# One-core attention and two MLPs: flag and shared columns on GpSimd, branches at the flag, the first sum of a block split one step ahead, TensorE's general path first

### What is the reference?

```python
def _attn_ref(q, k, v, n_global, n_local):
    scores = scale * np.matmul(q, k.transpose(0, 1, 3, 2))
    rel = pos[:, None] - pos[None, :]
    is_global = pos[None, :] < int(n_global)
    is_local = (rel >= 0) & (rel < int(n_local))
    keep = is_global | is_local
    dist = np.where(is_global & ~is_local, float(n_local), np.abs(rel).astype(np.float32))
    scores = np.where(keep, scores - slopes * dist, -1000000000.0)
    a = softmax(scores)          # with 1e-09 added to the sum
    return np.matmul(a, v)       # (2, 8, 768, 64), then x is (1536, 512)

def _moe_ref(x, w_in, w_out):    # w_in 512 x 2048, w_out 2048 x 512
    h = x @ w_in
    return np.maximum(0.01 * h, h) @ w_out

def _moe2_ref(x, w_in, w_out, a, b):
    h = x @ w_in
    P = a[0] + a[1] * h + a[2] * h**2 + a[3] * h**3
    Q = 1.0 + np.abs(b[0]) * np.abs(h) + np.abs(b[1]) * h**2
    return (P / (Q + 1e-06)) @ w_out
```

### Which lines change?

- The flag is computed by GpSimd with three instructions as soon as the counts are there; VectorE, which did it behind the near distances, no longer does.
- VectorE, GpSimd and ScalarE branch as soon as the flag is there. The near tables, and items 0 and 1 on VectorE, stand behind the branch now. TensorE branches after the scores of items 0 and 1, those of 2 and 3 stand behind it, and its filler products are 3 and 3 where they were 2 and 2.
- The distances of the 32 shared columns are computed by GpSimd behind its near tables instead of by VectorE in turn 2.
- On GpSimd the high part of the first weight slice moves from turn 2 to turn 1, the low part from turn 4 to turn 2.
- At a block's end in the first MLP the first of the four sums is split one step earlier, at the end of step `n - 1`; the second and third are now split together on VectorE.
- On TensorE the general path stands first in the code and the path taken here second, so that the branch at the start jumps and the end of the path does not.

```diff
@@ -40,7 +40,7 @@
     W = 2 * P
     COUNTS_DONE = 4
     NEAR_DONE = COUNTS_DONE + 4
-    DISTANCES_DONE = NEAR_DONE + 4
+    DISTANCES_DONE = NEAR_DONE + 2
     NEAR_BY_POOL = (0, 2, 4, 6, 7)
     NEAR_BY_ACT = (1, 3, 5)
     FAR_BY_ACT = KD - 1
@@ -198,6 +198,7 @@
         swapped_in = sem("swapped_in")
         flag_done = sem("flag_done")
         coef_done = sem("coef_done")
+        shared_done = sem("shared_done")
         near_by_pool = sem("near_by_pool")
         near_by_act = sem("near_by_act")
         table_done = sem("table_done")
@@ -412,9 +413,6 @@
             with sp.Else():
                 sp.wait_ge(iota_done, 6)
                 sp.wait_ge(setup, NEAR_DONE)
-                sp.wait_ge(near_by_pool, len(NEAR_BY_POOL))
-                sp.wait_ge(near_by_act, len(NEAR_BY_ACT))
-                sp.wait_ge(max_done, 4)
                 load_weights_out(0, 0)
                 load_weights_out(0, 1)
                 for f in range(2, NF):
@@ -544,9 +542,19 @@
                 pool.tensor_scalar(tables[0][:, h], tmp[2][:, 0:P], -SLOPES[h] / SCALE, 1.0,
                                    ALU.mult, ALU.mult).then_inc(near_by_pool, 1)
 
+            def shared_distances():
+
+                shared = slice(P, P + NGLOB)
+                pool.tensor_scalar(tmp[4][:, shared], key[:, shared], count[:, 0:1], BIG,
+                                   ALU.is_ge, ALU.mult).then_inc(shared_done, 1)
+                pool.wait_ge(shared_done, 1)
+                pool.tensor_scalar(tmp[2][:, shared], tmp[4][:, shared], count[:, 1:2], 1.0,
+                                   ALU.max, ALU.mult).then_inc(shared_done, 1)
+
             def far_table(h):
 
                 pool.wait_ge(setup, DISTANCES_DONE)
+                pool.wait_ge(shared_done, 2)
                 pool.tensor_scalar(tables[1][:, h], tmp[2][:, P:3 * P], -SLOPES[h] / SCALE, 1.0,
                                    ALU.mult, ALU.mult).then_inc(last_tables_done, 1)
 
@@ -563,23 +571,32 @@
                     split_v(j)
                     scale_p(j)
 
-            pool.wait_ge(setup, NEAR_DONE)
-            for h in NEAR_BY_POOL:
-                near_table(h)
+            pool.wait_ge(setup, COUNTS_DONE)
+            pool.tensor_scalar(flag_test[:, 0:1], count[:, 1:2], 1.0, 1.0, ALU.is_ge, ALU.mult).then_inc(flag_steps, 1)
+            pool.wait_ge(flag_steps, 1)
+            pool.tensor_scalar(flag_test[:, 1:2], count[:, 1:2], float(REACH), flag_test[:, 0:1],
+                               ALU.is_le, ALU.mult).then_inc(flag_steps, 1)
+            pool.wait_ge(flag_steps, 2)
+            pool.tensor_scalar(flag[:], count[:, 0:1], float(NGLOB), flag_test[:, 1:2],
+                               ALU.is_le, ALU.mult).then_inc(flag_done, 1)
             pool.wait_ge(flag_done, 1)
             fast = pool.value_load(flag[0:1, 0:1], min_val=0, max_val=1)
             with pool.If(fast > 0):
+                pool.wait_ge(setup, NEAR_DONE)
+                for h in NEAR_BY_POOL:
+                    near_table(h)
+                shared_distances()
                 for s in range(AHEAD):
                     if s >= 5:
                         split_early_x(s - 5)
                     scale_p(s)
+                    if s == 1:
+                        high_w_in(0)
                     if s == 2:
-                        high_w_in(0)
+                        low_w_in(0)
                     if s == 3:
                         for h in range(2 * FAR_BY_ACT, H):
                             far_table(h)
-                    if s == 4:
-                        low_w_in(0)
                 split_early_x(FIRST - 1)
                 split_w_in(1)
                 for n in range(1, OVER):
@@ -590,7 +607,7 @@
                 for i in range(2):
                     pool.wait_ge(qk_in[i], 16 * fills(i)[0])
                     pool.wait_ge(v_in_s[i], 16 * fills(i)[1])
-                pool.wait_ge(s_ready, 8)
+                pool.wait_ge(s_ready, 4)
                 pool.iota(cut(2560, S).bitcast(I32), [[-1, S]], base=0, channel_multiplier=1).then_inc(iota_done, 1)
                 pool.iota(cut(3328, S).bitcast(I32), [[1, S]], base=0, channel_multiplier=0).then_inc(iota_done, 1)
                 split_w_in(0)
@@ -784,38 +801,10 @@
             keep_busy(8)
             early_scores(0)
             early_scores(1)
-            keep_busy(2)
-            early_scores(2)
-            early_scores(3)
             pe.wait_ge(flag_done, 1)
-            keep_busy(2)
+            keep_busy(3)
             fast = pe.value_load(flag[0:1, 0:1], min_val=0, max_val=1)
-            with pe.If(fast > 0):
...
-            with pe.Else():
+            with pe.If(fast < 1):
                 gkT = cut(0, S)
                 gv = cut(768, TPB, P)
                 gqT = cut(2304, P)
@@ -852,6 +841,34 @@
                 pe.wait_ge(x_lo_done, 2 * PAIRS + 1)
                 for n in range(OVER):
                     step(n, False)
+            with pe.Else():
+                early_scores(2)
+                early_scores(3)
+                keep_busy(3)
+                for s in range(3, AHEAD):
+                    if s > 3:
+                        early_scores(s)
+                    if 3 < s < 7:
+                        if s > 4:
+                            pe.wait_ge(pt_copied, s - 4)
+                        keep_busy(1, p_bank(s - 3), ident[:])
+                    elif s == 3:
+                        pe.wait_ge(ident_done, 2)
+                    transpose_p(s - 3)
+                    if s >= 4:
+                        early_values(s - 4)
+                transpose_p(AHEAD - 3)
+                early_values(AHEAD - 4)
+                transpose_p(AHEAD - 2)
+                early_values(AHEAD - 3)
+                product_in(0, 0, SPLIT)
+                transpose_p(AHEAD - 1)
+                early_values(AHEAD - 2)
+                product_in(0, SPLIT)
+                early_values(AHEAD - 1)
+                product_in(1)
+                for n in range(2, OVER):
+                    step(n, True)
             for n in range(OVER, 2 * STEPS + LAG):
                 step(n, False)
 
@@ -876,6 +893,7 @@
             def make_tables(hp):
                 for h in (2 * hp, 2 * hp + 1):
                     act.wait_ge(setup, DISTANCES_DONE)
+                    act.wait_ge(shared_done, 2)
                     act.activation(tables[1][:, h], tmp[2][:, P:3 * P], ACT.Copy, scale=-SLOPES[h] / SCALE
                                    ).then_inc(table_done, 1)
 
@@ -1008,7 +1026,7 @@
                 if attend and AHEAD < j < PAIRS:
                     high_q(j)
                 if ends_block(n):
-                    block_end(n, range(KD - 1))
+                    block_end(n, range(1 if n < STEPS else 0, KD - 1))
                 if attend and AHEAD < j <= PAIRS:
                     split_x(j - 1)
                 if ends_block(n):
@@ -1029,6 +1047,8 @@
                     high_k(j + 1)
                 if attend and AHEAD <= j < PAIRS:
                     exps(j)
+                if ends_block(n + 1) and n + 1 < STEPS:
+                    block_end(n + 1, [0])
                 if n < STEPS:
                     high_g(n)
 
@@ -1046,13 +1066,13 @@
             load_keys(0, 0, first_qk_in)
             load_keys(0, 2)
             load_keys(1)
-            act.wait_ge(setup, NEAR_DONE)
-            for h in NEAR_BY_ACT:
-                act.activation(tables[0][:, h], tmp[2][:, 0:P], ACT.Copy, scale=-SLOPES[h] / SCALE
-                               ).then_inc(near_by_act, 1)
             act.wait_ge(flag_done, 1)
             fast = act.value_load(flag[0:1, 0:1], min_val=0, max_val=1)
             with act.If(fast > 0):
+                act.wait_ge(setup, NEAR_DONE)
+                for h in NEAR_BY_ACT:
+                    act.activation(tables[0][:, h], tmp[2][:, 0:P], ACT.Copy, scale=-SLOPES[h] / SCALE
+                                   ).then_inc(near_by_act, 1)
                 for s in range(AHEAD):
                     exps(s)
                     if 1 < s < FAR_BY_ACT + 2:
@@ -1311,11 +1331,9 @@
                 if attend and AHEAD < j < PAIRS:
                     low_q(j)
                 if ends_block(n):
-                    block_end(n, (0, 1))
+                    block_end(n, (1, 2) if n < STEPS else (0, 1, 2))
                 if attend and AHEAD < j <= PAIRS:
                     low_x(j - 1)
-                if ends_block(n):
-                    block_end(n, [2])
                 if attend and AHEAD <= j < PAIRS:
                     negated_scores(j)
                 if ends_block(n):
@@ -1371,7 +1391,7 @@
                 dve.scalar_tensor_tensor(within, others, count[:, 1:2], beyond, ALU.max, ALU.min).then_inc(setup, 1)
                 chain[0] += 1
 
-            reach, shared = slice(P + NGLOB, 3 * P), slice(P, P + NGLOB)
+            reach = slice(P + NGLOB, 3 * P)
 
             def test_reach():
 
@@ -1386,43 +1406,24 @@
```

(23 more changed lines are left out.)

### What did one profiled run look like?

One profiled execution on the slowest core, in us unless ns is written; L12 is line 12 of the kernel. 1 busy time (PEld: TensorE's weight loads), 2 busy tenths in 40 slices (PEclk: granted clock), 3 DMA queues, 4 the chain that ended last, 5 costly groups with the idle time before them and its releaser, 6 DMA issues.

```text
span 619.0 us, 9603 instructions
## 1 busy us (share of the span) xinstructions
PE 609.7 (98%) x3002; PEld 499.2 (81%) x3002; DVE 439.0 (71%) x973; ACT 355.9 (57%) x790; POOL 465.4 (75%) x601
## 2 busy tenths in 40 slices
PE   7999999999999999999999999999999999999997
PEld 5568888888788888888888888888888888888885
DVE  6884775667776776542222399888888888888886
ACT  6753555556655655332212377666776666777665
POOL 5998997888788878866766766766776776676673
PEclk9999999999999999999999999999999999999999
DMA  9848337512121210023322300000010000100001
GB/s 230 198 119 241 103 101 223 148 39 68 35 68 36 74 46 18 6 69 102 99 82 93 103 1 2 0 1 1 1 68 2 1 0 1 68 1 1 2 1 68
DMA packets 63320, 38.97 MB, mean 63 GB/s; under 512 B 8480, under 2 KB 57632, under 8 KB 63264
## 3 DMA queue, kind: packets, MB, share of 16 engines
q1 hardware_dynamic: 61664, 37.51, 21.3%
q10 hardware_dynamic: 1600, 0.79, 0.5%
HBM read 34.08 MB, written 3.15 MB: 60 GB/s over the span
## 4 chain that ended last, share of the span: by engine, by line
PE 86%; POOL 6%; DVE 4%; issue 1%; ACT 1%; DMA 1%; SPq 1%; DVEq 0%; POOLq 0%
PE ps L721 39%; PE ps L752 37%; PE ps L651 3%; PE ps L635 2%; PE ps L664 2%; POOL arena L530 1%; POOL wi_lo L502 1%; PE ps L618 1%; POOL wo_lo L514 1%; PE ps L679 1%; PE ps L677 1%; PE ps L678 1%; POOL v_lo L486 1%; POOL wo_hi L512 1%; DMA counts<-in_sizes_dram 0%
## 5 line engine op out<-in xcount | busy, mean ns | idle before, releaser
L721 PE MATMUL ps<-xT_hi,wi_lo 128*128 128x512 f32 x384 | 152.3, 397 | 0.0
L721 PE MATMUL ps<-xT_hi,wi_hi 128*128 128x512 f32 x384 | 149.9, 390 | 0.3 <-DVE g_lo L1228 0.3
L721 PE MATMUL ps<-xT_lo,wi_hi 128*128 128x512 f32 x384 | 150.1, 391 | 0.0
L502 POOL TENSOR_TENSOR wi_lo<-w_raw,wi_hi 128x512 fp32r<-128x512 f32 x96 | 124.6, 1298 | 8.0
L514 POOL TENSOR_TENSOR wo_lo<-w_raw,wo_hi 128x512 fp32r<-128x512 f32 x94 | 122.2, 1300 | 7.8
L497 POOL TENSOR_SCALAR wi_hi<-w_raw 128x512 fp32r<-128x512 f32 x96 | 59.6, 621 | 48.0 <-PE ps L721 46.4
L512 POOL TENSOR_SCALAR wo_hi<-w_raw 128x512 fp32r<-128x512 f32 x94 | 59.9, 637 | 44.5 <-PE ps L752 44.5
L1228 DVE TENSOR_TENSOR g_lo<-ps,g_hi 128x512 fp32r<-128x512 f32 x92 | 63.2, 687 | 32.2 <-ACT g_hi L967 31.9
L721 PEld LDWEIGHTS ps<-xT_hi,wi_hi 128*128 128x128 f32 x384 | 72.2, 188 | 15.1 <-issue 1.0
L967 ACT ACTIVATE g_hi<-ps 128x512 fp32r<-128x512 f32 x92 | 55.4, 602 | 49.7 <-DVE ps L1220 45.9
L721 PEld LDWEIGHTS ps<-xT_lo,wi_hi 128*128 128x128 f32 x384 | 72.1, 188 | 14.2 <-issue 0.2
(11 more groups left out here) (109 smaller groups left out, 1148.4 us busy)
## 6 DMA issues: line engine op xcount, KB each, us to landing
w_raw<-in_moe_w_in_dram SPq DMA_DIRECT2D x32, 256.0 KB, 3.0
w_raw<-in_moe_w_out_dram SPq DMA_DIRECT2D x32, 256.0 KB, 3.1
arena<-in_k_dram SPq DMA_DIRECT2D x59, 64.0 KB, 2.4
arena<-in_q_dram SPq DMA_DIRECT2D x56, 64.0 KB, 2.4
arena<-in_v_dram SPq DMA_DIRECT2D x12, 256.0 KB, 4.3
out_dram<-arena SPq DMA_DIRECT2D x12, 256.0 KB, 2.2
arena<-in_v_dram SPq DMA_DIRECT2D x10, 192.0 KB, 3.8
arena<-in_k_dram SPq DMA_DIRECT2D x3, 448.0 KB, 5.2
```

The costliest lines, as they stand in the source:

```text
L502: pool.tensor_tensor(wi_lo[:, n % 2], w_raw[:, n % NF, 0:512], wi_hi[:, n % 2].bitcast(F32), ALU.subtract).then_inc(wi_lo_done, 1)
L721: mm = pe.matmul(dst, ws[:, n % 2, w], xs[:, kd, tok], start=i == 0, stop=i == 3 * KD - 1)
```

### How fast was the old version?

| | |
|---|---|
| median of 3 runs | 620.52 us (620.31 to 621.07) |
| the profiled execution's own time | 620.84 us |
| its span in the trace | 619.0 us |
| PE busy | 609.7 us (98%) |
| DVE busy | 439.0 us (71%) |
| ACT busy | 355.9 us (57%) |
| POOL busy | 465.4 us (75%) |
| share of PE in the chain that ended last | 86% |
| granted TensorE clock | 1.00 of full speed |

### What was predicted before the run?

The prediction took TensorE as the bound from about 20 us on, fed at the start by chains on VectorE and GpSimd. Its terms 1.3 + 0.4 + 0.2 = 1.9 us gave 618.6 us, range 617.6 to 619.9.

### Faster or slower?

New time over old: 1.0137, so slower.

The changed kernel took 629.15 us (median, 628.55 to 631.27) against 620.8 us measured beside it: a ratio of 1.0137, 95% interval 1.0108 to 1.0166. It is slower by 8.4 us where 1.9 us less was forecast.

What follows compares the result with a forecast made beforehand.

Steps and rivals of the forecast that it cites:

- The rival named in the prediction: TensorE's jump at the start: code takes 3 us to arrive, item 2's scores some 2 us later, 621.8 us; chance 0.05.
- The start: Kernel start: 0.6 us net from VectorE's chain plus 0.9 us from GpSimd's low split, together 1.5 us, counted as 1.3.
- Moving the low split of the weights to turn 2: GpSimd, turns 4 to 8: the 1.27 us split ahead of the scaling mostly fills idle time in turn 2, 0.9 us less.
- The block's end: First block's end: a 0.7 us split less ends TensorE's 0.29 us wait for the last low split, 0.4 us gained.
- The end of TensorE's path: Where TensorE's path ends: 0.30 us lost in 4.00, taken for the jump over the general path; 0.2 us comes back.

### Why was the prediction wrong: the jump on TensorE cost 8.8 us, not a few tenths?

**The main cause.** With the general code first, TensorE's branch at the start jumps to code that is not there yet. The next instruction came 8.2 us after the flag (the value that every engine branches on), two score products later TensorE stood for another 2.05 us, and the whole kernel took 629.15 us for 620.8. With nothing but TensorE's two paths put back in their old order the changed kernel took 620.32 us (ratio to the kernel before 1.0001, 0.9983 to 1.0019). With nothing but that order exchanged, the kernel before took 626.98 us (1.0096, 1.0065 to 1.0127); it had the first stop alone. So the order alone is the loss.

**What the 8.8 us are made of.** (a) The code had to be fetched through the DMA engines, which were full with the first loads until 12.5 us: its 16 KB packet started between 11.5 and 12.0 us for a flag at 6.1. With the weight and value loads held back it started between 8.5 and 9.0 us, the time from flag to first score fell from 8.2 to 5.1 us and the kernel from 629.15 to 626.6 us. (b) The second stop stayed at 2.03 us, with queues idle as its code was asked for (DMA share 0.09 and 0.02), and in both kernels a second 16 KB packet started at about the time that it began. The Trainium skill, "Runtime: NRT & Kernel Launch", section "Instruction fetch mechanics", says that code is fetched ahead only in sequence, in blocks of 16 KiB, and that a taken branch to a block not at hand waits for a DMA of it. By that rule the first stop must come, and the trace agrees, with one 16 KB packet for each stop. That the second comes because a block ends just behind the jump's target is an inference. (c) While TensorE stood still its clock was taken down to 0.50 (1.2 GHz), from about 8.8 to 22.5 us. Where the order alone was exchanged the first transpose was 4.6 us late and the first MLP step 6.9 us: 2.3 us of that run went in the turns between, most of them at half clock. How the changed kernel's own loss divides between clock and fetch was not measured by itself; the scores of item 2 (an item is one tile of tokens for one pair of heads) came 6.2 us later than with the order put back (14.37 for 8.15) and the second stop adds 2.05, which leaves 0.6 us of the 8.9 at the first MLP step. The execution it is compared with ran at half rate itself until 13.5 us, so this is not the whole price of the clock.

**The rival named in the prediction was the one that came true, at the wrong price.** The prediction saw that a jump could wait for its code, gave it 3 us "as long as the first small load took", and a chance of 0.05; its sum had no term for it. The failed step is that price: the small load was issued first, at 0.75 us, with a DMA share of 0.11 in the first 2.5 us, while the jump asked for its code when that share was 1.16 to 1.20. In place of 3 us it took 8.2 from flag to first score, the one stop became two, and the clock fell.

**The start was forecast 1.3 us earlier; without the jump it was 0.65 to 0.97 us later.** (0.16 and 0.19 us of these are that the counts arrived later in those executions.) That term of the sum failed too, at these places. The rows are of the kernel with the order put back where nothing else is said:
- The near tables were forecast to begin near 6.4 us (before: 5.93) and began at 7.16; VectorE's first item, which waits for them, at 7.49, before at 6.39. GpSimd needs 0.33, 0.40 and 0.35 us for the three 128x1 instructions of the flag and ends at 6.17, which is only 0.25 us earlier than VectorE, which did them in 0.15, 0.29 and 0.16. Reading the flag and branching left GpSimd idle for 0.99 us more. The tables came 1.2 us later, where 0.5 was counted.
- The first scaling on GpSimd began at 9.87 us where it had begun at 8.85. Half of that is the late tables, as the reciprocal it waits for began at 9.08 for 8.58. The other half is the shared columns, 0.42 and 0.40 us on GpSimd directly ahead of it. The change took them off VectorE, where the second of them had 0.33 us, and put them on the engine that was next in need.
- Moving the low split of the weights to turn 2 does free the place ahead of item 5 as forecast: with the order put back and more filler products, GpSimd is 1.8 us behind the kernel before at item 3 (14.75 for 12.96) and 0.55 behind at item 5 (18.25 for 17.70). But in turn 2 it was not free. VectorE's 128x2 sum for item 3, 0.39 us in the kernel before, took 1.18 us and ended with the split. With the low split back in its late place it took 0.16. The Trainium skill, "GPSIMD Engine Reference", section "1. Specifications", has GpSimd's SBUF interfaces shared with VectorE and names instructions in a 2-port mode or with two SBUF inputs as those that contend. The trace agrees as far as the sum goes, 1.18 us beside a split of 1.26 that was itself no longer than elsewhere; that a port mode is the reason no run here shows.
- Between this sum and the reciprocal that needs it VectorE stood for 0.53 or 0.54 us in all five kernels with the changed VectorE code, with the low split late as well, and for 0.10 in the kernel before. This too makes item 3 late, and it is not the split; its cause is open.
- The clock was the other candidate and fell. With more filler products (products without use that keep TensorE busy) the rate stayed full from 4 us on, and the start was still 0.65 us later than before; counted from the arrival of the counts it was 0.45 us later than in the kernel before with as much filler. What each of the four points above costs by itself was not isolated; putting the low split back late was inconclusive (621.67 against 620.32 us, both spread over 4 us).

**The block's end was right and a little undersized.** Forecast 0.4 us; in all five profiles that hold this part of the change and only there, VectorE's step 18 comes 0.59 to 0.62 us earlier relative to step 17, and TensorE's wait of 0.3 us for the last low split is gone.

**The end of TensorE's path was right in kind.** Forecast 0.2 us, from 0.30 us of idle time that the profile puts down to `g_lo` of VectorE. The better sign is the weight load behind the jump over the general path, which has 0.69 us of "issue" ahead of it in the kernel before:

```profile
260.87 0.19 PEld L721 LDWEIGHTS ps<-xT_hi,wi_hi 128*128 128x128 f32 x1 [0.69 <-issue]
```

It has 0.17 to 0.69 us in the five kernels with this jump, and the profile shows none in the three without. From step 31 to 32 the kernel before needed 5.91 us, the changed one 5.37 and the one with the order alone exchanged 5.33: 0.5 us back. But with the jump there the cost varies, and what sets it no run shows: 5.35, 5.52 and 5.80 us in three other kernels, and 7.4 us in the one with the order put back and more filler, where TensorE stopped twice. So it was partly luck that the kernel before had 0.5 us to give back. The kernel with the order put back and more filler was 0.18 us ahead of the kernel before at step 31 and 1.33 us behind it at step 32. The kernel with the order put back alone has this jump again and still needed 0.4 us less there than the kernel before. That and the 0.6 us at the block's end offset its start, 0.97 us later, and leave 620.32 against 620.5.

### What carries over to other kernels?

Put the path that is taken straight behind its branch on every engine, TensorE above all, while the queues are full with first loads; a jump cost a fetch of code behind those loads, a second stop in the changed kernel, and the clock. Only TensorE's jump was measured. Before moving small work to GpSimd "because it idles", add up its own durations and the branch in a row and see what it then delays: the first scaling here. Judge a change of many parts like this one part at a time: two gains of half a microsecond were invisible under one loss of nine. And when two traces are compared by the start of a step, look first whether their inputs arrived together: here the load of the counts alone moved the start by up to 0.5 us.

### What did the runs show of the hardware?

- A jump on TensorE stopped it for 7.25 us with full DMA engines (share 1.16 to 1.20), 3.38 us with part of the loads held back (0.63 in the stretch from 7.5 us), and a second time for 2.03 to 2.05 us when its packet started into idle ones (0.09 and 0.02). Each stop ended 1.9 to 3.1 us after its 16 KB instruction packet had started. With the jump late in the kernel the step took from 5.35 us, where 5.32 to 5.37 are needed without it, to 7.4 us.
- The page's clock reads 1.00 ahead of the first change that the trace holds, even where the products run at half rate (0.79 us for a pair that took 0.49 two microseconds later). One execution at half rate until 27.5 us has a mean clock of 1.00 and was the slowest of its five, 630.05 us beside 626.2 to 626.9. At the start of a kernel the durations have to be read, not the clock.
- With denser filler in the first 10 us all ten executions of the kernel before spread over 0.9 us, for the 4.5 us of the same kernel without it beside them; its median did not fall (620.69 for 620.77 us).
- A 128x2 operation of VectorE once lasted as long as a 128x512 subtraction on GpSimd that ran beside it: 1.18 us, for 0.39 at the same item in the kernel before. Not all of VectorE's work is held up so: beside the split of the kernel before (15.65 to 16.92 us) a 128x256 copy out of PSUM took 0.43 us, as elsewhere.
